# Attention in front of two expert layers: shift and copies moved off ScalarE, rough scores as 64-row tile pairs

**Profiler page.** How to read it: one execution, slowest core, us unless ns; L and a number is a source line. 1 busy time by engine, 2 the same in 40 slices (tenths; PEclk the granted TensorE clock), 3 DMA queues, 4 the chain that set the end, 5 groups by cost and what they waited for, 6 DMA issues and landing times.

```text
span 1218.9 us, 19540 instructions
## 1 busy us (share of the span) xinstructions
PE 1170.1 (96%) x6502; PEld 1027.6 (84%) x6502; DVE 653.2 (54%) x978; ACT 651.5 (53%) x1047; POOL 524.0 (43%) x380
## 2 busy tenths in 40 slices
PE   5999999999999999999999999994999999999997
PEld 3666666666799999999999999994999999999997
DVE  6778888887355446454645442324443444334443
ACT  4888888888544435544444433332544455444544
POOL 5444554454245424453444412231455444454443
PEclk9999999999999999999999999995999999999999
DMA  2253222212333323324233423333566656676654
GB/s 69 72 187 111 56 56 56 56 51 81 111 107 105 110 98 105 104 85 168 77 103 103 160 93 104 104 124 98 192 224 232 214 175 214 207 232 232 216 195 168
DMA packets 181885, 160.22 MB, mean 131 GB/s; under 512 B 31600, under 2 KB 156016, under 8 KB 181840
## 3 DMA queue, kind: packets, MB, share of 16 engines
q1 hardware_dynamic: 178960, 148.01, 38.0%
q0 software_dynamic: 2880, 11.63, 2.5%
HBM read 141.65 MB, written 19.72 MB: 132 GB/s over the span
## 4 chain that ended last, share of the span: by engine, by line
PE 88%; POOL 4%; issue 2%; DVE 2%; ACT 2%; DMA 1%; SPq 0%; POOLq 0%; ACTq 0%; DVEq 0%
PE banks L1092 12%; PE banks L1129 10%; PE banks L1131 10%; PE banks L1130 10%; PE banks L1188 6%; PE banks L1195 6%; PE banks L1192 6%; PE banks L1261 4%; PE banks L1263 4%; PE banks L1262 4%; PE banks L1052 3%; PE banks L1077 3%; PE banks L1078 3%; POOL wout_lo L484 2%; PE banks L1064 2%
## 5 line engine op out<-in xcount | busy, mean ns | idle before, releaser
L484 POOL TENSOR_TENSOR wout_lo<-w_raw,wout_hi 128x768 fp32r<-128x768 f32 x145 | 268.2, 1854 | 445.4 <-ACT wout_hi L643 441.8
L643 ACT CAST wout_hi<-w_raw 128x768 fp32r<-128x768 f32 x146 | 121.7, 834 | 120.6 <-PE banks L1263 77.6
L826 DVE TENSOR_TENSOR win_lo<-w_raw,win_hi 128x768 fp32r<-128x768 f32 x147 | 151.9, 1034 | 30.7 <-ACT win_hi L637 23.6
L1092 PE MATMUL banks<-prob,v_ones 112*128 112x448 f32 x384 | 167.6, 541 | 0.7 <-ACT even_raw L589 0.7
L1188 PE MATMUL banks<-g_hi,wout_lo 128*128 128x448 f32 x384 | 144.0, 375 | 0.3 <-DVE g_lo L835 0.3
L833 DVE TENSOR_TENSOR g_raw<-g_raw 128x448 f32<-128x448 f32 x64 | 54.0, 844 | 166.8 <-ACT g_raw L654 166.7
L1129 PE MATMUL banks<-xhi,win_lo 128*128 128x448 f32 (+1 forms) x384 | 141.1, 367 | 1.1 <-DVE logits L878 1.1
L1195 PE MATMUL banks<-g_hi,wout_hi 128*128 128x448 f32 x384 | 141.9, 369 | 0.0
L1192 PE MATMUL banks<-g_lo,wout_hi 128*128 128x448 f32 x384 | 141.9, 369 | 0.0
L1130 PE MATMUL banks<-xlo,win_hi 128*128 128x448 f32 (+1 forms) x384 | 140.4, 366 | 0.0
L1131 PE MATMUL banks<-xhi,win_hi 128*128 128x448 f32 (+1 forms) x384 | 140.4, 366 | 0.0
(11 more groups left out here) (146 smaller groups left out, 2365.1 us busy)
## 6 DMA issues: line engine op xcount, KB each, us to landing
w_raw<-in_moe_w_dram SPq DMA_DIRECT2D x168, 384.0 KB, 3.7
w_raw<-in_moe_w_in_dram SPq DMA_DIRECT2D x64, 384.0 KB, 3.9
w_raw<-in_moe_w_out_dram SPq DMA_DIRECT2D x64, 384.0 KB, 4.5
xrow<-sorted_rows SPq DMA_DIRECT2D x11, 772.0 KB, 6.4
sorted_rows<-empty_row SPq DMA_DIRECT2D x8, 772.0 KB, 4.2
qk_raw<-in_q_dram SPq DMA_DIRECT2D x48, 112.0 KB, 2.4
qk_raw<-in_k_dram SPq DMA_DIRECT2D x48, 112.0 KB, 2.2
v_ones<-in_v_dram SPq DMA_DIRECT2D x48, 112.0 KB, 2.5
```

What stands on the lines that cost most here:

```text
L484: pool.tensor_tensor(wout_lo[c % 2][:], w_raw[c % RAW][:, 1], wout_hi[c % 2][:].bitcast(F32), ALU.subtract).then_inc(w_out_low, 1)
L826: dve.tensor_tensor(win_lo[c % 2][:], w_raw[c % RAW][:, 0], win_hi[c % 2][:].bitcast(F32), ALU.subtract).then_inc(w_in_low, 1)
L1092: mm = pe.matmul(weigh, v_ones[r][:, t], prob[m % 3][:, t], start=(t == 0), stop=(t == TB - 1))
```

**Starting point.**

- time, median of 3 runs: 1221.91 us (1221.6 to 1223.14)
- profiled execution: 1220.9 us, span 1218.9 us
- TensorE busy: 1170.1 us, 96% of the span
- VectorE busy: 653.2 us, 54%
- ScalarE busy: 651.5 us, 53%
- GpSimd busy: 524.0 us, 43%
- attention, 130 to 250 us: PE, DVE, ACT, POOL busy: 120.00, 99.84, 101.65, 63.95 us of 120

**Reference program.**

```python
# q, k, v: (4, 12, 448, 64); 48 heads of 448 tokens, head size 64
q_n, k_n = q / rms(q) * g_q, k / rms(k) * g_k          # rms with 1e-6 under the root
scores = q_n @ k_n.T / sqrt(64)
attn = exp(scores - scores.max(-1))                     # per row
attn = attn / (attn.sum(-1) + 1e-9)
x = (attn @ v)                                          # -> (1792, 768), heads side by side
h = relu(x @ w_in) ** 2                                 # 768 x 2048
x = h @ w_out                                           # 2048 x 768
# then one of 8 experts for each token (argmax of x @ w_gate), 768 -> 1024 -> 768,
# times the softmax gate and a sigmoid of x @ w_output_gate
```

**Change tried.** The rough scores of a pair of tiles are made from the high parts alone, one tile with rows 0 to 63 of q_hh and k_hl, the other with rows 64 to 127 of q_hh and k_oh. The second copies of the high parts are made by transfers from one place of the on-chip memory to another, where ScalarE and VectorE made them. The maxima are turned by one transpose into four rows, where four wrote one row, and the shift is a product on VectorE with a mask of minus ones, four rows high, where it was one row scaled on ScalarE. The sums of squares of head m+5 move up in VectorE's step.

```diff
@@ -66,6 +66,7 @@
 
         ident_set = sem("ident_set")
         const_set = sem("const_set")
+        mask_set = sem("mask_set")
         ones_set = sem("ones_set")
         gains_loaded = sem("gains_loaded")
         gains_set = sem("gains_set")
@@ -85,8 +86,8 @@
         row_max = sem("row_max")
         max_turned = sem("max_turned")
         shift_set = sem("shift_set")
-        q_copied = sem("q_copied")
-        k_copied = sem("k_copied")
+        q_copied = [sem(f"q_copied{r}") for r in range(3)]
+        k_copied = [sem(f"k_copied{r}") for r in range(3)]
         scored = sem("scored")
         exped = sem("exped")
         weighed = sem("weighed")
@@ -156,6 +157,8 @@
         msq = [asb(f"msq{r}", [QP, 2, TB]) for r in range(2)]
         rrms = [asb(f"rrms{r}", [QP, 2, TB]) for r in range(2)]
 
+        minus_one_at = asb("minus_one_at", [TB, TB, QP])
+
 
         q_hh = [asb(f"q_hh{r}", [P, S], F32R) for r in range(3)]
         k_hl = [asb(f"k_hl{r}", [P, S], F32R) for r in range(3)]
@@ -324,6 +327,8 @@
 
                 if there(u, m + 6) and not (isinstance(u, int) and m == FIRST):
                     load_qk(u, m + 6)
+                if there(u, m + 3):
+                    copy_halves(u, m + 3)
                 if there(u, m + 1):
                     load_v(u, m + 1)
 
@@ -337,6 +342,16 @@
                         sp.wait_ge(fill_set, 2)
                     sp.dma_start(sorted_rows[e * N:e * N + BT].rearrange("(j p) c -> p j c", p=P),
                                  empty_row[:].unsqueeze(1).broadcast_to([P, 2, ROW])).then_inc(filled, 16)
+
+            def copy_halves(u, m):
+
+                i, r = 6 * u + m, m % 3
+                sp.wait_ge(q_high, i + 1)
+                if behind(u, m, 3):
+                    sp.wait_ge(scored, 2 * i - 4)
+                sp.dma_start(q_hh[r][D:P].bitcast(F32), q_hh[r][0:D].bitcast(F32)).then_inc(q_copied[r], 16)
+                sp.wait_ge(k_high, i + 1)
+                sp.dma_start(k_hl[r][0:D].bitcast(F32), k_oh[r][D:P].bitcast(F32)).then_inc(k_copied[r], 16)
 
             def load_qk(u, m):
                 i, r = 6 * u + m, m % 3
@@ -428,6 +443,10 @@
             pool.affine_select(out=ident[:], in_=ident[:], compare_op=ALU.not_equal, fill=1.0, base=0,
                                pattern=[[-1, P]], channel_multiplier=1).then_inc(ident_set, 1)
             pool.memset(neg_half[:], -0.5).then_inc(ident_set, 1)
+            pool.memset(minus_one_at[:], 0.0).then_inc(mask_set, 1)
+            pool.wait_ge(mask_set, 1)
+            pool.affine_select(out=minus_one_at[:], in_=minus_one_at[:], compare_op=ALU.not_equal, fill=-1.0, base=0,
+                               pattern=[[-1, TB], [0, QP]], channel_multiplier=1).then_inc(mask_set, 1)
             for r in range(2):
                 pool.memset(v_ones[r][:, :, half(r)[1]], 1.0).then_inc(ones_set, 1)
             pool.memset(ones_c[:], 1.0).then_inc(tri_set, 1)
@@ -555,13 +574,6 @@
                     act.wait_ge(weighed, i - 2)
                 act.activation(prob[r][:, 2 * c:2 * c + 2], score[:, 2 * c:2 * c + 2], ACT.Exp).then_inc(exped, 1)
 
-            def set_shift(u, m):
-                i, r = 6 * u + m, m % 3
-                act.wait_ge(max_turned, i + 1)
-                if isinstance(u, int) and m == 0:
-                    act.wait_ge(const_set, 6)
-                act.activation(q_ml[r][0:1], turn[0:1], ACT.Copy, scale=-1.0).then_inc(shift_set, 1)
-
             def high_q(u, m):
                 i, r = 6 * u + m, m % 3
                 act.wait_ge(turned, i + 1)
@@ -574,11 +586,6 @@
                 if isinstance(u, int) and m == 0:
                     act.wait_ge(const_set, 6)
                 act.copy(k_oh[r][D:P], turn[D:P]).then_inc(k_high, 1)
-
-            def high_q_again(u, m):
-                i, r = 6 * u + m, m % 3
-                act.wait_ge(q_high, i + 1)
-                act.copy(q_hh[r][D:P], q_hh[r][0:D].bitcast(F32)).then_inc(q_copied, 1)
 
             def read_head(u, m):
                 i = 6 * u + m
@@ -608,14 +615,11 @@
                     read_head(u, m - 2)
                 if there(u, m):
                     exp_half(u, m, 0)
-                if there(u, m + 1):
-                    set_shift(u, m + 1)
                 if there(u, m):
                     exp_half(u, m, 1)
                 if there(u, m + 3):
                     high_q(u, m + 3)
                     high_k(u, m + 3)
-                    high_q_again(u, m + 3)
                 if there(u, m + 5) and not filling(u, m):
                     square(u, m + 5)
                 n, phase = finishing(u, m)
@@ -770,6 +774,15 @@
                     dve.wait_ge(inv_rms, i - 1)
                 dve.tensor_scalar(msq[r][:], ssq[r][:], 1.0 / D, EPS_RMS, ALU.mult, ALU.add).then_inc(mean_sq, 1)
 
+            def set_shift(u, m):
+                i, r = 6 * u + m, m % 3
+                dve.wait_ge(max_turned, i + 1)
+                if isinstance(u, int) and m == 0:
+                    dve.wait_ge(const_set, 6)
+                    dve.wait_ge(mask_set, 2)
+                dve.tensor_tensor(q_ml[r][0:TB].rearrange("p (t q) -> p t q", t=TB), turn[0:TB, 0:QP].unsqueeze(1).broadcast_to([TB, TB, QP]),
+                                  minus_one_at[:], ALU.mult).then_inc(shift_set, 1)
+
             def max_half(u, m, c):
                 i, r = 6 * u + m, m % 3
                 dve.wait_ge(rough, 2 * i + c + 1)
@@ -789,10 +802,6 @@
                 i, r = 6 * u + m, m % 3
                 dve.wait_ge(k_high, i + 1)
                 dve.tensor_tensor(k_hl[r][D:P], turn[D:P], k_oh[r][D:P].bitcast(F32), ALU.subtract).then_inc(k_low, 1)
-
-            def copy_k(u, m):
-                r = m % 3
-                dve.tensor_copy(k_hl[r][0:D], k_oh[r][D:P].bitcast(F32)).then_inc(k_copied, 1)
 
             def invert(n, part):
                 cols = slice(part * QP, part * QP + QP)
@@ -806,17 +815,17 @@
                 n, phase = finishing(u, m)
                 if n is not None and 1 <= phase <= TB:
                     invert(n, phase - 1)
+                if there(u, m + 1):
+                    set_shift(u, m + 1)
                 if there(u, m + 2):
                     max_half(u, m + 2, 0)
+                if there(u, m + 5) and not filling(u, m):
+                    sums_of_squares(u, m + 5)
                 if there(u, m + 3):
                     low_q(u, m + 3)
                     low_k(u, m + 3)
                 if there(u, m + 2):
                     max_half(u, m + 2, 1)
-                if there(u, m + 3):
-                    copy_k(u, m + 3)
-                if there(u, m + 5) and not filling(u, m):
-                    sums_of_squares(u, m + 5)
                 if m == FIRST + 1:
                     set_gain()
             over_heads(dve, step)
@@ -1044,13 +1053,15 @@
             def rough_half(u, m, c):
                 i, r = 6 * u + m, m % 3
                 if c == 0:
-                    pe.wait_ge(q_copied, i + 1)
-                    pe.wait_ge(k_copied, i + 1)
+                    pe.wait_ge(q_copied[r], 16 * (2 * u + m // 3 + 1))
+                    pe.wait_ge(k_copied[r], 16 * (2 * u + m // 3 + 1))
                 if c == 1 or behind(u, m, 1):
                     pe.wait_ge(row_max, 2 * i + c)
-                for t in range(2 * c, 2 * c + 2):
-                    mm = pe.matmul(rough_bank[t % 2], q_hh[r][:, t * QP:(t + 1) * QP], k_hl[r][:], start=True, stop=True)
-                mm.then_inc(rough, 1)
+
+                t = 2 * c
+                pe.matmul(rough_bank[0], q_hh[r][0:D, t * QP:(t + 1) * QP], k_hl[r][0:D], start=True, stop=True)
+                t = 2 * c + 1
+                pe.matmul(rough_bank[1], q_hh[r][D:P, t * QP:(t + 1) * QP], k_oh[r][D:P], start=True, stop=True).then_inc(rough, 1)
 
             def turn_maxima(u, m):
 
@@ -1060,9 +1071,7 @@
                     pe.wait_ge(k_low, i + 2)
                 elif isinstance(u, int):
                     pe.wait_ge(k_low, HEADS)
-                for t in range(TB):
-                    mm = pe.transpose(turn[0:1, t * QP:(t + 1) * QP], maxima[r][:, t:t + 1], ident[0:QP, 0:QP])
-                mm.then_inc(max_turned, 1)
+                pe.transpose(turn[0:TB, 0:QP], maxima[r][:], ident[0:QP, 0:QP]).then_inc(max_turned, 1)
 
             def score_half(u, m, c):
                 i, r = 6 * u + m, m % 3
```

**After the run.** The kernel now needs 4.4% more time.

The changed kernel takes 1275.98 us (1273.08 to 1277.13, 4 runs) against 1222.05 us in the same comparison, a ratio of 1.0436 with a 95% interval of 1.0416 to 1.0457: 53.9 us slower. The prediction was 1264 us, with 1243 to 1282.

What follows compares the result with a forecast made beforehand. The prediction took TensorE to bound attention before, and a loop through ScalarE and VectorE after: about 7.3 us a head, 1.05 more over 43 steps, 45 us, less about 3 us at the ends, giving 1264 us, range 1243 to 1282.

Steps and rivals of the forecast that it cites:

- TensorE sets the pace before the change: In the attention stage TensorE has no gap and sets the pace, one head taking 6.22 us.
- The ring and its members: Attention: ScalarE's high parts and square, VectorE's sums, low parts and second maximum, TensorE's turnings close a loop of 7.15 us.
- The stretch from the turning of the maxima to the next high q: In attention, the time from TensorE's turning of the maxima to ScalarE's next high q falls from 2.13 to about 1.7 us.
- The shift behind the inversion: Turning of a head waits for VectorE's shift, behind the inversion in four steps of six: 0.1 to 0.3 us more.
- The gain of the tiles: Rough scores on TensorE: if two 64-row tiles run side by side, each half saves one matmul, some 0.2 us.
- The single turning: On TensorE in attention three of four turnings of maxima go, saving about 0.23 us a head.
- The transfers stay off the path: The transfers have some 3 us to land before the next rough scores and should stay off the path.
- The sum: Attention: 1.05 us more a step over 43 steps, 45 us slower, less about 3 us won at both ends.
- The strongest way to the other side: In attention the squares do not gate, VectorE's work of about 5.8 us a head sets the pace: 1203 us; faster 0.05.

**Why the direction was right and which terms were wrong.**

The main cause is the place of the sums of squares in VectorE's order. The change put the sums of head m+5 ahead of the low parts of head m+3, while ScalarE makes the square of head m+5 only after the high parts of head m+3. So a ring closes: turning of a head, high q, high k, square, sums, low parts, second maximum, turning of maxima, next turning. With the sums put back behind the second maximum, and nothing else, the time went from 1275.98 to 1224.04 us: 52 of the 54 us. With the square taken first on ScalarE, and VectorE's order left as changed, it was 1223.12 us, so the cost is the wait for the square and not the work in front of the low parts. With the order alone in the kernel before, the time was 1330.07 us, so it needs none of the other parts.

- **TensorE sets the pace before the change: right.** It was busy in all 120 us from 130 to 250 us, and with the ring open it was so again. What was added to its work or taken from it showed in the time of a head: 6.22 us before, 6.57 with the tiles alone, 5.95 with the sums put back and the tiles out.
- **The ring and its members: right. Its length: near, and partly by luck.** The prediction had a period of 7.15 us and 0.1 to 0.3 us more for the shift, about 7.3. Measured were 7.32 us in steps without an inversion on VectorE early in attention, where the shift is not on the path, and 7.43 us on the mean of 43. The part from high q to the end of the square took 1.85 us as predicted; the sums with the mean took 0.92 us to the next operation, where 0.8 was put. The second maximum released the turning of the maxima in 0.05 us, where 0.35 was put from its end to that turning. That error and the one of the next point, the other way, nearly cancel.
- **The stretch from the turning of the maxima to the next high q: mis-sized.** It was 2.13 us before and was put at 1.7, as the tiles and the single turning were to shorten it by 0.43 us. It measured 2.01 to 2.16. Its four pieces in the chain of work (turning of maxima, rough scores, weighing, turning of a head) came to 1.93 us before and to 1.99 us in the ring: the turning of maxima fell from 0.39 only to 0.26 us there, and the pair with its weighing took 1.33 us in place of 1.16.
- **The shift behind the inversion, put at 0.1 to 0.3 us: too large, and not shown apart.** In the four steps of six with an inversion the shift ends 1.30 us after the turning of the maxima began, in the others 0.90 us, and the turning of the head starts 1.44 to 1.53 us after it in place of 1.43. So the shift can account for 0.1 us at most. In two of the four the sums with the mean also took 1.01 us to the next operation, in place of 0.92. In one step of six without an inversion the turning of the head starts at 1.57 us, and there it waited for GpSimd's normalized q and k, which the prediction did not have in the ring. No run moved the shift by itself.
- **The gain of the tiles: wrong.** The prediction took 0.2 us off each half of the rough scores, as two 64-row tiles run side by side, and had TensorE at 5.6 us a head. They do run side by side: both start within 0.01 us of each other. But a pair takes 0.38 us, where two full matmuls took 0.40, and the weighing behind it 0.19 us more. In place of 0.4 us won, a head loses 0.35 us. With the tiles alone in the kernel before the time was 1236.3 us, 14 us slower. This is also why no gain was left once the order was put back, with a head at 6.28 us: with the sums back and the tiles out, the other parts of the change kept, the time was 1211.36 us, 10.9 us faster than before.
- **The single turning: near, outside the ring.** About 0.23 us was put, 0.29 us was measured (0.39 to 0.10) where TensorE sets the pace.
- **The transfers stay off the path: right.** They land after 2.1 and 2.3 us, they share in no listed wait, and the 1211.36 us were reached with them in place.
- **The sum: 12 us low.** The prediction used 1.05 us a step over 43 steps and took off 3 us won at the ends of attention. In the profiled executions the 43 steps took 1.21 us more each, 52 us. Nothing was won at the ends: what lies outside these steps took about 2 us more than before. So 7 us of the 12 are the steps and 5 us the ends.
- **The strongest way to the other side** was that the squares come early enough and 1203 us result. They come early enough only if ScalarE's order is changed too, and even then the time was 1223.12 us, for the tiles had eaten what the rest had won.

The Trainium skill bears on the tiles in two places. "TensorEngine Tiling (Array Packing)", section "Key Properties", says that changing the tiling mode, not merely the tile, drains TensorE. The traces agree with that: going from matmuls of 112 rows to a pair of 64 rows and back, each weight load began only 0.07 us before the end of the matmuls ahead of it, by the chain of work, where loads at the same places began 0.25 to 0.54 us before that end without tiles. The same section says that different tiles load weights and multiply in parallel, and this too is seen, with both loads of a pair at 161.68 us. No run kept the 64-row mode over a longer sequence, so that a drain is the mechanism, rather than another bar to loading ahead, is read from the trace and not tested by itself.

**What to carry to other kernels.**

When an operation is moved up in one engine's fixed order, look at where its input is made in the order of the engine that makes it: if that lies behind something the moved operation now holds up, a ring closes and its length, not anybody's work, is the period. Add up the ring from the rows before making the move, or move the producer as well. A pair of half-height tiles amid full-height matmuls must win more than the two weight loads that it brings into the open; here it did not, by 0.35 us a head.

**What the runs showed of the hardware that was not expected.**

- Two matmuls of 64 rows in the two halves of the array, between matmuls of more rows, took 0.38 us from start to next start, one weight load of 0.17 us and one stream; two full ones, with loads hidden, took 0.40. The first load of the operation behind costs a further 0.19 us.
- VectorE's copy of 64 x 448 values from on-chip memory to on-chip memory was fast or slow with what GpSimd did. From 120 to 260 us of the kernel before, 19 of 23 copies took 0.38 us, and GpSimd ran nothing during any of them; the other four took 0.89 to 0.90 us, and each shared 0.63 to 0.64 us with an operation of GpSimd. In the kernel with the order alone all 16 copies of that stretch shared 0.42 to 0.78 us with GpSimd, and they took 0.65 to 0.96 us. No run moved GpSimd's work to test it.
- The granted clock was 1.00 from 30 to 250 us in the kernel before. In the changed kernel it fell once in that stretch: TensorE was busy in 0.34 us of the 2 us from 30 to 32 us, and the clock was 0.53 from 32 to 34 us and 0.61 from 34 to 36 us, so it was mostly at 1.2 GHz, the lower of its two levels. That turn of the ring took 8.55 us in place of 7.32, a loss of 1.2 us of the 54. With the order alone it fell more often: in one of the places TensorE was busy in 0.48 of the 2 us from 88 to 90 us, and the clock was 0.50 from 92 to 94 us.
